# Odd rows and tables on 128 partitions, and the closing of a limit dealt over tiles, in an FFT and mixture-of-experts kernel

## The chip, the cores and the metric

The kernel runs on one core of a Trainium2 chip. The metric is the time of one launch in microseconds (us) on the device, and the figure given for a kernel is the median of its runs.

## The reference

An input x of 4 x 2496 x 256 goes through a two-dimensional Fourier transform (its real part is kept) and then through two mixture-of-experts layers of 8 experts each. The first layer gives every token to an expert under a limit of N // E tokens per expert, in the order of the logits over all tokens and experts; the second takes the best expert of each token.

```python
def _moe_ref(x, w_gate, w1, w2):
    cap = N // E
    logits = x @ w_gate
    order = np.argsort(-logits.flatten())
    for idx in order:                       # assigns token by token until all have an expert
        tok, e = (int(idx) // E, int(idx) % E)
        if assigned[tok] >= 0 or counts[e] >= cap:
            continue
        assigned[tok] = e
        counts[e] += 1
...
    for e in range(E):
        h = np.maximum(x[mask] @ w1[e], 0.0)
        out[mask] = h @ w2[e]
```

With N = 9984, D = 256, E = 8, F = 1024 the limit is 1248 tokens.

## The kernel before

**The transform.** The sequence is folded by symmetry, so that for each of the four batches b there are two loads, one of rows with an even place (partitions 0 to 127) and one of rows with an odd place (104 rows, of which the DMA takes 112 partitions: LOADED, L44). Each load is two DMAs, x (L607) and its mirrored copy (L608), of 6 x 256 floats, 6 KB, per partition. SP's queue issues them in the order even, odd, even, odd. In between it issues the tables: the cosines for the even rows (L610), the sines (L612), the cosines for the odd rows in two pieces (L614) and the sines for the odd rows (L616). The last three have 939, 936 and 1875 floats per partition and are loaded on 112 partitions too. There are two buffers: from the third load on (L606) a load waits until VectorE has added the two halves of the load two before it (L1623, the first step of `fold`). VectorE then forms the sums and differences (L1627 to L1637), TensorE multiplies (L977 for even rows, L986 for odd rows), and VectorE joins the results (`joined`, L1652 to L1678). The odd rows are used on 104 partitions (LANES) in both kernels. After the transform come the feature step, and then the assignment to experts.

**The assignment.** It goes in seven phases (0 to 6). In a phase `name` writes each token's best open expert (`best`, `hot8`); `compare` tests the tokens against 32 probes in three or four pieces (L1786, one instruction per piece), for three or four rounds; TensorE counts; at the end `accept` marks the tokens above the limit found, TensorE counts them (`new_count`), and the phase is *closed*: `subtract` (L1848) takes them from the room that is left, `shut` (L1852, L1853) closes full experts, `reopen` (L1857) gives `left_open`, `slots` (L1869, L1870) counts the closings, and `expert_of` (five instructions, L1861 to L1865) turns the count into an expert's number, for the loads of weights by SP and the splitting of weights by GpSimd. Phases 0 to 4 run before the first expert stage. Phases 5 and 6 run on VectorE *inside* the first expert stage, and the place of each step is fixed by tables keyed by the tile's number n.

**The first expert stage** has 8 experts of 10 tiles of 128 tokens, n = 0 to 79, in groups of 4, 4 and 2 tiles. Within a group, TensorE does for each tile a pair of transposes for a tile of the next group (L1192, `x_turn`) and then 24 matmuls (`result`); after the group it does the eight steps of `hidden` for the next group. ScalarE and then VectorE (L2072, `x_out`) split each transposed tile into a high and a low part. The transposes number t wait until the `x_out` of tile t - 2 is done; `hidden` of a group waits for the group's last `x_out`. VectorE's program has, for each tile, an `x_out` and behind it `routing(n)`, the steps of the assignment that belong to this tile. So a long `routing(n)` holds the next `x_out`, and that holds TensorE. During `hidden` VectorE does eight `h_out` (L2079) with the router's small steps between them.

What stands at which tile before: phase 5 is closed at n = 10, with its `name` for phase 6, `slots` and `expert_of(5)`; the compares of phase 6, first round, stand at n = 11, 12 and 13. Phase 6 is closed at n = 22, with `expert_of(6)` and `expert_of(7)`. n = 23 masks `hot8` (L2028, L2029). n = 24 computes the flag (L2034 to L2037), then a sum and a running sum over the tokens (L2039, L1874) and `tot_b`, from which TensorE makes a prefix (L1092) within tile 25. n = 25 adds the prefix to `quota` (L2044), and n = 26 and 27 turn that into positions.

Of the kernel before, what the change touches and what calls it, by code (L numbers as in the profile page):

```python
# [28 lines left out]
P = 128  # L29
B, S, D = 4, 2496, 256  # L30
N = B * S
E, F = 8, 1024
# [8 lines left out]
OR = QUARTER // OC  # L41
PARTS = ((0, 2 * EC), (2 * EC, 2 * EC + 2 * OC))
LANES = (P, OR)
LOADED = (P, 112)  # L44
NC = PARTS[1][1]
PIECE_AT = (0, 2 * EC * KQ, (2 * EC + OC) * KQ, (2 * EC + OC) * KQ + OC * KREST)
NU = 4 * B + 2
# [21 lines left out]
SERIAL = 5  # L69
# [4 lines left out]
FINAL_AT = 6  # L74
# [54 lines left out]
def group_of(n):  # L129

    e, k = divmod(n, TPE)
    gi = max(i for i in range(NG) if FIRSTS[i] <= k)
    return e * NG + gi, k - FIRSTS[gi]


PLACES_AT = STEP[FINAL_AT + 1]
ACCEPT_AT = {STEP[G + 1]: ph for G, (ph, r) in COMPARE_AT.items() if r == rounds(ph) - 1}
NEW_AT = {n + 1: ph for n, ph in ACCEPT_AT.items()}
CLOSE_AT = {n + 2: ph for n, ph in ACCEPT_AT.items()}
FIRST_COMPARE_AT = {n + 3 + c: (ph + 1, c) for n, ph in ACCEPT_AT.items() if ph + 1 < E - 1 for c in range(3)}  # L140
HOT_LAST_AT = max(CLOSE_AT) + 1
COUNTED_BEHIND = {group_of(n)[0]: ph for n, ph in NEW_AT.items() if group_of(n)[0] != group_of(n + 1)[0]}
BATCHES_AT = {PLACES_AT + 4 + b: range(b, b + 1) for b in range(BATCHES)}
PIECES = [2, 2, 1, 1, 1, 1] + [0] * (TPE - 6)
# [108 lines left out]
def build_program(nc, x, x_rev, cos_n, sin_n, const, wg1, w1a, w2a, w2a_t, wg2, wo2, w1b, w2b, out):  # L253
    ctx = ExitStack()
    with ctx, nc.allow_non_contiguous_dma("a few rows of logits"):
# [344 lines left out]
        def _(sp):  # L600
            for n, (b, h) in enumerate(loads):
# [3 lines left out]
                c0, c1 = PARTS[h]  # L605
                w = LOADED[h]  # L606
                sp.dma_start(xlow[0:w, u, 0:c1 - c0], x[b, 0:w, c0:c1]).then_inc(s_low[u], 16)  # L607
# [978 lines left out]
        def _(dve):  # L1586
            chain = Count(dve, s_dve)
            link = chain.link
# [186 lines left out]
            def name(link, src):  # L1775

                link(dve.tensor_reduce(best[:, 0:NT1], src, AX.X, ALU.max))
                if src is not log8:
                    link(dve.tensor_tensor(best[:, 0:NT1], best[:, 0:NT1], taken[:, 0:NT1], ALU.min))
                link(dve.tensor_tensor(hot8[:], src, each_e(best), ALU.is_equal))  # L1780
# [74 lines left out]
            def reopen(link):  # L1855

                link(dve.tensor_tensor(left_open[:], left[:], pen_e[:], ALU.add))  # L1857

            def expert_of(link, slot):

                link(dve.tensor_scalar(eq_f[:], slot_f[:], float(slot), None, ALU.is_equal))  # L1861
                dve.tensor_reduce(alone[:, slot:slot + 1], eq_f[:], AX.X, ALU.add)
                link(dve.tensor_tensor(opens[:], eq_f[:], cc("iota")[:, 0:E], ALU.mult))
                link(dve.tensor_reduce(id_f[:], opens[:], AX.X, ALU.add))
                dve.tensor_scalar(order_i[:, slot:slot + 1], id_f[:], float(E - 1), None, ALU.min).then_inc(s_order, 1)  # L1865

            def slots(link):

                link(dve.tensor_scalar(opens[:], left[:], 0.0, None, ALU.is_gt))  # L1869
                link(dve.tensor_tensor(slot_f[:], slot_f[:], opens[:], ALU.add))  # L1870
# [109 lines left out]
            def routing(n):  # L1980

                link = on_limit.link
                G, j = group_of(n)
                q = list_width(1)
                for b in BATCHES_AT.get(n, ()):
                    one_hots(link, BATCHES + b, b, RING, hot_q, q)
                if n - 1 in BATCHES_AT:
                    now = BATCHES_AT[n - 1]
                    dve.wait_ge(s_hot_used, BATCHES + now[-1] + 1)
                    sums = acc[:].rearrange("p (o q) -> p o q", o=2)  # L1990
                    if now[0] == 0:
                        link(dve.tensor_copy(sums, list_at()))
                    else:
                        link(dve.tensor_tensor(sums, sums, list_at(), ALU.add))
                    dve.sem_inc(s_added, len(now))
                    if now[-1] == BATCHES - 1:
                        rows(link, sums, *LISTS[1])
                        dve.sem_inc(m1.row, 1)
                if n == PLACES_AT + 5 + BATCHES:
                    tokens(link, *LISTS[1])  # L2000
                if j == 0 and G - 1 in COMPARE_AT:
                    ph, r = COMPARE_AT[G - 1]
                    step(link, ph, r)
                    if n in ACCEPT_AT:
                        accept(link, ph)
                if j == 0 and G in COMPARE_AT and COMPARE_AT[G][1]:
                    raise_table(link, *COMPARE_AT[G])
                if G in COMPARE_AT and COMPARE_AT[G][1]:
                    if j + 1 < TILES[G % NG]:
                        compare(*COMPARE_AT[G], j, j + 1)  # L2010
                    else:
                        compare(*COMPARE_AT[G], j)
                if n == GT - 1:
                    tokens(link, *LISTS[0])
                if n in CLOSE_AT:
                    ph = CLOSE_AT[n]
                    if ph not in COUNTED_BEHIND.values():
                        counted_new(link, ph)
                    subtract(link)
                    shut(link, open_log)  # L2020
                    reopen(link)
                    name(link, open_log)
                    slots(link)
                    expert_of(link, ph)
                    if G == FINAL_AT:
                        expert_of(link, E - 1)
                if n == HOT_LAST_AT:
                    link(dve.tensor_scalar(new_b[:, 0:NT1], taken[:, 0:NT1], 0.0, None, ALU.is_gt))  # L2028
                    dve.tensor_tensor(hot8[:], hot8[:], each_e(new_b), ALU.mult).then_inc(s_new, 1)  # L2029
                if n in FIRST_COMPARE_AT:  # L2030
                    ph, c = FIRST_COMPARE_AT[n]
                    compare(ph, 0, c, c + 1)
                if n == PLACES_AT:
                    dve.tensor_scalar(surs[:, E:2 * E], alone[:], 1.0, None, ALU.not_equal)  # L2034
                    link(dve.tensor_tensor(surs[:, 0:E], cnt[:], left[:], ALU.subtract))
                    link(dve.tensor_reduce(move[:], surs, AX.X, ALU.max))
                    dve.tensor_scalar(flag[:], move[:], 0.0, None, ALU.is_gt).then_inc(s_flag, 1)  # L2037
                    dve.wait_ge(s_given, E)
                    link(dve.tensor_tensor(A, A, hot8[:].rearrange("p j e -> p e j"), ALU.add))  # L2039
                    running(link)  # L2040
                    slot_base(link, 1)
                if n == PLACES_AT + 1:
                    dve.wait_ge(s_pre, 2)
                    link(dve.tensor_tensor(quota[:], quota[:], bank[7][:, 160:160 + E], ALU.add))  # L2044
                    dve.sem_inc(s_prefixed, 1)
                if n == PLACES_AT + 2:
                    positions(link, 0)
                if n == PLACES_AT + 3:
                    positions(link, 1)
# [186 lines left out]
            with dve.If(open_ == 1):  # L2236
# [19 lines left out]
                with dve.Fori(0, E - 1) as ph:  # L2256
                    n = [0]
# [215 lines left out]
```

## Time and profile before

| quantity | value |
|---|---|
| runs | 1317.27, 1310.38, 1316.09 us |
| median | 1316.09 us |
| the profiled execution: its own time | 1311.51 us |
| its span in the profile | 1309.7 us |
| TensorE busy | 1242.3 us (95%) |
| VectorE busy | 734.2 us (56%) |
| ScalarE busy | 334.8 us (26%) |
| GpSimd busy | 511.9 us (39%) |
| mean granted TensorE clock | 0.936 of full speed |

A row of a timeline gives an instruction's start and length in us; brackets behind it give the idle time of its engine ahead of it and what ended that. The tables by windows give for each stretch the busy time of every engine, the granted clock of TensorE, and what the DMA engines moved.

### The profile page before, as it was taken

The numbers are of one execution on the slowest core, as the hardware profiler recorded it, in microseconds if no ns is written. First come the engines' busy times: TensorE is split into PE (matmuls) and PEld (weight loads), VectorE is DVE, ScalarE is ACT, GpSimd is POOL, SyncE is SP. The second block draws the span as 40 slices with busy tenths as digits, with TensorE's granted clock in tenths as the row PEclk, the third lists the DMA queues.
The fourth block names the chain that finished last, engine by engine and source line by source line (L and its number), as shares of the span: only waits on it lengthen the run. The fifth ranks groups of instructions, "written<-read, shape, count | busy, mean of one in ns | idle before, by whom it ended". The sixth has DMA issues, their size and how long they took to land.

```text
span 1309.7 us, 30048 instructions
## 1 busy us (share of the span) xinstructions
PE 1242.3 (95%) x10052; PEld 1162.7 (89%) x10053; DVE 734.2 (56%) x2028; ACT 334.8 (26%) x830; POOL 511.9 (39%) x531
## 2 busy tenths in 40 slices
PE   7996888899898999999999989999999999999996
PEld 4785888689797888899989889999999999999995
DVE  5977888775767766754544537334333443344332
ACT  0043010232232333333333322222222222222221
POOL 0000023354646565556565634313542343445411
PEclk8997555699999999999999999999999999999998
DMA  9947232132222213131322122211322121322110
GB/s 293 270 139 250 74 122 66 29 117 73 70 69 73 65 48 98 42 104 53 101 77 77 64 83 75 76 44 36 107 80 76 48 96 46 106 76 69 48 44 18
DMA packets 64105, 114.69 MB, mean 88 GB/s; under 512 B 7737, under 2 KB 47682, under 8 KB 64017
## 3 DMA queue, kind: packets, MB, share of 16 engines
q1 hardware_dynamic: 40512, 71.15, 17.1%
q0 software_dynamic: 11808, 31.03, 7.3%
q10 hardware_dynamic: 11696, 11.36, 3.2%
q8 instruction: 51, 0.84, 0.3%
q14 instruction: 38, 0.30, 0.1%
HBM read 80.36 MB, written 34.45 MB: 88 GB/s over the span
## 4 chain that ended last, share of the span: by engine, by line
PE 80%; DVE 12%; DMA 4%; issue 2%; ACT 1%; SPq 0%; POOL 0%; ACTq 0%; DVEq 0%; POOLq 0%
PE bank L1180 23%; PE bank L1182 23%; PE bank L1181 23%; DMA arena<-in_x_rev 2%; PE bank L1039 2%; PE bank L1056 2%; PE bank L1331 1%; DVE arena L1786 1%; PE bank L986 1%; PE bank L1192 1%; PE bank L1111 1%; DMA spectrum<-arena 1%; PE bank L977 1%; PE bank L1008 1%; DVE hT_low L2079 1%
## 5 line engine op out<-in xcount | busy, mean ns | idle before, releaser
L1180 PE MATMUL bank<-weights_high,hT_high 128*128 (+2 forms) x1328 | 388.8, 293 | 0.1
L1182 PE MATMUL bank<-weights_high,hT_low 128*128 (+2 forms) x1328 | 379.1, 285 | 0.0
L1181 PE MATMUL bank<-weights_low,hT_high 128*128 (+2 forms) x1328 | 378.7, 285 | 0.0
L1180 PE MATMUL bank<-xT_high,weights_high 128*128 128x256 f32 (+2 forms) x1072 | 333.9, 311 | 5.1 <-DVE xT_low L2072 4.4
L1182 PE MATMUL bank<-xT_high,weights_low 128*128 128x256 f32 (+2 forms) x1072 | 330.6, 308 | 0.0
L1181 PE MATMUL bank<-xT_low,weights_high 128*128 128x256 f32 (+2 forms) x1072 | 329.6, 307 | 0.0
L1180 PEld LDWEIGHTS bank<-weights_high,hT_high 128*128 128x128 f32 x1328 | 251.3, 189 | 0.4 <-DVE hT_low L2406 0.3
L1182 PEld LDWEIGHTS bank<-weights_high,hT_low 128*128 128x128 f32 x1328 | 251.1, 189 | 0.0
L1181 PEld LDWEIGHTS bank<-weights_low,hT_high 128*128 128x128 f32 x1328 | 250.6, 189 | 0.0
L1180 PEld LDWEIGHTS bank<-xT_high,weights_high 128*128 128x128 f32 x1072 | 204.0, 190 | 18.8 <-DVE xT_low L2072 5.1
L1182 PEld LDWEIGHTS bank<-xT_high,weights_low 128*128 128x128 f32 x1072 | 203.2, 190 | 11.3
L1181 PEld LDWEIGHTS bank<-xT_low,weights_high 128*128 128x128 f32 x1072 | 203.2, 190 | 9.9
L2406 DVE SCALAR_TENSOR_TENSOR hT_low<-bank,hT_high 128x512 fp32r<-128x512 f32 x172 | 118.8, 691 | 149.6 <-ACT hT_high L1556 149.5
L1556 ACT ACTIVATE hT_high<-bank 128x512 fp32r<-128x512 f32 x172 | 102.9, 598 | 377.2 <-PE bank L1182 377.2
L897 POOL DMA_INDIRECT out_y<-arena,tokb x86 | 84.6, 983 | 279.5 <-DVE tokb L2421 269.1
L2079 DVE SCALAR_TENSOR_TENSOR hT_low<-bank,hT_high 128x512 fp32r<-128x512 f32 (+1 forms) x192 | 112.5, 588 | 132.8 <-ACT hT_high L1468 131.2
L761 POOL DMA_INDIRECT arena<-spectrum,idxe x80 | 80.4, 1005 | 176.2 <-PE bank L1192 158.8
L1468 ACT ACTIVATE hT_high<-bank 128x512 fp32r<-128x512 f32 (+1 forms) x192 | 99.6, 519 | 136.4 <-PE bank L1182 136.2
L2418 DVE TENSOR_SCALAR arena<-bank,gate_tok 128x256 f32<-128x256 f32 x86 | 41.6, 484 | 148.6 <-PE bank L1182 148.6
L743 POOL TENSOR_TENSOR weights_low<-raw,weights_high 128x512 fp32r<-128x512 f32 x72 | 96.0, 1333 | 57.6 <-DVE arena L1786 27.1
L770 POOL DMA_INDIRECT middle<-arena,place_i x80 | 83.0, 1037 | 44.9 <-issue 23.2
L1476 ACT COPY arena<-bank 128x272 f32<-128x272 f32 x80 | 30.8, 386 | 183.5 <-PE bank L1182 183.5
(282 smaller groups left out, 1399.1 us busy)
## 6 DMA issues: line engine op xcount, KB each, us to landing
arena<-middle ACTq DMA_DIRECT2D x43, 258.0 KB
spectrum<-arena SPq DMA_DIRECT2D x39, 256.0 KB, 3.0
arena<-in_w2a_t SPq DMA_DIRECT2D x8, 1024.0 KB, 5.0
raw<-in_w1a SPq DMA_DIRECT2D x8, 1024.0 KB, 5.2
raw<-in_w2a SPq DMA_DIRECT2D x8, 1024.0 KB, 5.6
raw<-in_w1b SPq DMA_DIRECT2D x8, 1024.0 KB, 5.0
raw<-in_w2b SPq DMA_DIRECT2D x8, 1024.0 KB, 5.6
arena<-in_x SPq DMA_DIRECT2D x4, 768.0 KB, 5.2
```

The costliest lines, as they stand in the source:

```text
L743: pool.tensor_tensor(low, src, high.bitcast(F32), ALU.subtract).then_inc(m.split, 1)
L761: pool.indirect_dma_start(xg4[u], None, spectrum, bass.IndirectOffsetOnAxis(idxe[s][:, k:k + 1], 0)).then_inc(m.got[u], 16)
L770: pool.indirect_dma_start(middle, bass.IndirectOffsetOnAxis(place_i[gi][:, j:j + 1], 0), rows1[:, FIRSTS[gi] + j, 0:ROW], None, bounds_che ...
L897: pool.indirect_dma_start(out, bass.IndirectOffsetOnAxis(tokb[j][:], 0), yb[j], None, bounds_check=N - 1, oob_is_err=False).then_inc(m2.se ...
L1180: pe.matmul(out_, a[0], b[0], start=start, stop=False)
L1181: pe.matmul(out_, a[0], b[1], start=False, stop=False)
L1182: return pe.matmul(out_, a[1], b[0], start=False, stop=stop)
L1468: act.activation(hT_split[0][:, f, 0:w], bank[2 + (gi * FCH + f) % 3][:, 0:w], ACT.Relu).then_inc(m.h_high, 1)
L1556: act.activation(hT_split[0][:, q * FCH // HB:(q + 1) * FCH // HB, 0:W2], bank[H_BANKS[q]][:].rearrange("p (f n) -> p f n", n=W2), ACT.Rel ...
L2079: dve.scalar_tensor_tensor(out=hT_split[1][:, f, 0:w], in0=bank[2 + (gi * FCH + f) % 3][:, 0:w], scalar=0.0, in1=hT_split[0][:, f, 0:w].bi ...
L2406: dve.scalar_tensor_tensor(out=lo, in0=bank[H_BANKS[q]][:].rearrange("p (f n) -> p f n", n=W2), scalar=0.0, in1=hi.bitcast(F32), op0=ALU.m ...
L2418: dve.tensor_scalar(yb[j], bank[5 + j][:, 0:D], gt[:, :, 0:1].rearrange("p a b -> p (a b)"), None, ALU.mult)
```

## The change

Four things are changed. LOADED is 128 in place of 112 partitions for the odd rows, so that x, its mirror and the odd tables are loaded on all partitions; the arithmetic stays on 104. The closing of phase 5 is dealt out: `subtract`, `shut` and `reopen` stay at n = 10; `name` goes to n = 11, ahead of the first compare; `slots` to n = 14, behind that tile's compare; `expert_of(5)` to n = 21. Phase 6 leaves out `reopen` (whose result nobody reads any more), has `name` at n = 23 and `slots` at n = 24, and `expert_of(6)` and `expert_of(7)` at n = 25. The flag moves from n = 24 to n = 25, behind these and ahead of the wait for the prefix.

```diff
-LOADED = (P, 112)
+LOADED = (P, P)
...
+SLOTS_AT = (min(CLOSE_AT) + 4, max(CLOSE_AT) + 2)
...
                     subtract(link)
                     shut(link, open_log)
-                    reopen(link)
+                    if ph + 1 < E - 1:
+                        reopen(link)
+                if n - 1 in CLOSE_AT:
                     name(link, open_log)
+                if n in SLOTS_AT:
                     slots(link)
-                    expert_of(link, ph)
-                    if G == FINAL_AT:
-                        expert_of(link, E - 1)
+                if n == PLACES_AT - 3:
+                    expert_of(link, SERIAL)
                 if n == HOT_LAST_AT:
                     link(dve.tensor_scalar(new_b[:, 0:NT1], taken[:, 0:NT1], 0.0, None, ALU.is_gt))
...
-                if n == PLACES_AT:
+                if n == PLACES_AT + 1:
+                    for slot in range(E - 2, E):
+                        expert_of(link, slot)
                     dve.tensor_scalar(surs[:, E:2 * E], alone[:], 1.0, None, ALU.not_equal)
                     link(dve.tensor_tensor(surs[:, 0:E], cnt[:], left[:], ALU.subtract))
                     link(dve.tensor_reduce(move[:], surs, AX.X, ALU.max))
                     dve.tensor_scalar(flag[:], move[:], 0.0, None, ALU.is_gt).then_inc(s_flag, 1)
+                if n == PLACES_AT:
                     dve.wait_ge(s_given, E)
```

Here CLOSE_AT = {10: 5, 22: 6}, SERIAL = 5, PLACES_AT = 24, HOT_LAST_AT = 23, E = 8. Line numbers of the changed kernel are higher than before by 1, and by 6 in `stage1`.

VectorE's queue at tiles 10 to 13 (expert 1, first group), before. L2072 is `x_out`, here of tiles 15 and 16; `arena` holds the open logits, `hot8` and the probes' results.

```order
L1848 TENSOR_TENSOR left<-left,cnt 128x8
L1852 TENSOR_SCALAR pen_e<-left 128x8
L1853 TENSOR_TENSOR arena<-arena,pen_e 128x624
L1857 TENSOR_TENSOR left_open<-left,pen_e 128x8
L1777 TENSOR_REDUCE best<-arena 128x78
L1779 TENSOR_TENSOR best<-best,taken 128x78
L1780 TENSOR_TENSOR arena<-arena,best 128x624
L1869 TENSOR_SCALAR opens<-left 128x8
...
L1865 TENSOR_SCALAR order_i<-id_f 128x1
L2072 TENSOR_TENSOR xT_low<-bank,xT_high 128x2x128
L1786 TENSOR_TENSOR arena<-best,arena 128x768
L2072 TENSOR_TENSOR xT_low<-bank,xT_high 128x2x128
```

The same place in the changed kernel:

```order
L1849 TENSOR_TENSOR left<-left,cnt 128x8
L1853 TENSOR_SCALAR pen_e<-left 128x8
L1854 TENSOR_TENSOR arena<-arena,pen_e 128x624
L1858 TENSOR_TENSOR left_open<-left,pen_e 128x8
L2078 TENSOR_TENSOR xT_low<-bank,xT_high 128x2x128
L1778 TENSOR_REDUCE best<-arena 128x78
L1780 TENSOR_TENSOR best<-best,taken 128x78
L1781 TENSOR_TENSOR arena<-arena,best 128x624
L1787 TENSOR_TENSOR arena<-best,arena 128x768
L2078 TENSOR_TENSOR xT_low<-bank,xT_high 128x2x128
L1787 TENSOR_TENSOR arena<-best,arena 128x896
```

Four instructions in place of fourteen stand ahead of the `x_out` of tile 15; the three of `name` stand now between the `x_out` of tiles 15 and 16, and seven are gone from here.

VectorE's queue at tiles 22 and 23 of the changed kernel (expert 2, end of the first group); before, L1857, `name`, `slots` and two `expert_of` (16 instructions in all) stood between the last of the first four rows and the `x_out`:

```order
L1843 TENSOR_REDUCE cnt<-bank 128x8
L1849 TENSOR_TENSOR left<-left,cnt 128x8
L1853 TENSOR_SCALAR pen_e<-left 128x8
L1854 TENSOR_TENSOR arena<-arena,pen_e 128x624
L2078 TENSOR_TENSOR xT_low<-bank,xT_high 128x2x128
L1778 TENSOR_REDUCE best<-arena 128x78
L1780 TENSOR_TENSOR best<-best,taken 128x78
L1781 TENSOR_TENSOR arena<-arena,best 128x624
L2031 TENSOR_SCALAR new_b<-taken 128x78
L2032 TENSOR_TENSOR arena<-arena,new_b 128x624
```

The `x_out` of tile 27, for which the next `hidden` waits, stands ahead of `name` now.

SP's queue at the start, before; in the changed kernel each 112 is 128 and the order is the same:

```order
L607 DMA arena<-in_x 128x1536
L608 DMA arena<-in_x_rev 128x1536
L610 DMA arena<-in_cos 128x1878
L607 DMA arena<-in_x 112x1536
L608 DMA arena<-in_x_rev 112x1536
L612 DMA arena<-in_sin 128x1878
L614 DMA arena<-in_cos 112x939
L614 DMA arena<-in_cos 112x936
L616 DMA arena<-in_sin 112x1875
L607 DMA arena<-in_x 128x1536
```

No DMA moved here; seven of the first thirteen grew by 16 partitions.

## Rows read from the trace of the kernel before

**Rows 1.** The page: the chain that ended last, by engine

```profile
PE 80%; DVE 12%; DMA 4%; issue 2%; ACT 1%; SPq 0%; POOL 0%; ACTq 0%; DVEq 0%; POOLq 0%
```

**Rows 2.** The same chain in order of time, first 90 us: start, us, what

```profile
2.94 12.50 DMA arena<-in_x_rev
...
17.62 16.96 DMA arena<-in_x_rev
...
55.64 6.62 PE bank L986 x48
```

**Rows 3.** Timeline of VectorE, 0 to 60 us

```profile
27.47 0.47 DVE L1664 TENSOR_TENSOR arena<-arena,bank 128x311 f32<-128x311 f32 x1
29.07 1.76 DVE L1623 TENSOR_TENSOR arena<-arena 128x1536 f32<-128x1536 f32 x1 [1.12 <-DMA arena<-in_x_rev]
...
34.61 1.76 DVE L1623 TENSOR_TENSOR arena<-arena 104x1536 f32<-104x1536 f32 x1 [1.91 <-DMA arena<-in_x_rev]
```

**Rows 4.** Windows: stretch, busy by engine, clock, DMA share, GB/s

```profile
5.00:7.00 2.00, 2.00 (x10) 0.88 (x9) 0.00 (x0) 0.00 (x0) 0.00 (x0) 1.00 1.06 439
...
11.00:13.00 2.00, 2.00 (x6) 1.41 (x7) 0.28 (x1) 0.00 (x0) 0.00 (x0) 0.74 1.00 252
...
25.00:27.00 2.00, 2.00 (x17) 2.00 (x16) 0.94 (x3) 0.00 (x0) 0.00 (x0) 1.00 1.02 418
...
31.00:33.00 2.00, 1.12 (x3) 0.82 (x4) 1.70 (x2) 0.00 (x0) 0.00 (x0) 0.86 0.98 248
```

**Rows 5.** Timeline of TensorE, 0 to 60 us

```profile
18.76 5.09 PE L977 MATMUL bank<-arena 128*128 128x313 f32 x12 [2.68 <-DMA arena<-in_sin]
```

**Rows 6.** Timeline of TensorE, tiles 11 to 13 and the hidden step behind

```profile
340.22 0.38 PE L1192 MATMUL bank<-cst,arena 128*128 128x128 f32 x2
...
350.33 0.66 PE L1192 MATMUL bank<-cst,arena 128*128 128x128 f32 x2 [3.46 <-DVE xT_low L2072]
...
354.93 0.39 PE L1180 MATMUL bank<-xT_high,weights_high 128*128 128x512 f32 x1
```

**Rows 7.** Timeline of VectorE, tiles 10 and 11

```profile
340.11 1.22 DVE L1848 TENSOR_TENSOR left<-left,cnt 128x8 f32<-128x8 f32 x1
...
343.93 0.80 DVE L1777 TENSOR_REDUCE best<-arena 128x78 f32<-128x624 f32 x1
...
346.70 0.79 DVE L1869 TENSOR_SCALAR opens<-left 128x8 f32<-128x8 f32 x1
...
349.77 0.41 DVE L2072 TENSOR_TENSOR xT_low<-bank,xT_high 128x256 fp32r<-128x256 f32 x1
350.10 1.61 DVE L1786 TENSOR_TENSOR arena<-best,arena 128x768 bf16<-128x768 f32 x1
```

**Rows 8.** Timeline of VectorE, tiles 21 to 23

```profile
415.26 0.42 DVE L2072 TENSOR_TENSOR xT_low<-bank,xT_high 128x256 fp32r<-128x256 f32 x1 [0.74 <-ACT xT_high L1460]
...
418.64 1.15 DVE L1857 TENSOR_TENSOR left_open<-left,pen_e 128x8 f32<-128x8 f32 x1
...
423.18 0.16 DVE L1861 TENSOR_SCALAR eq_f<-slot_f 128x8 f32<-128x8 f32 x1
...
423.91 0.41 DVE L2072 TENSOR_TENSOR xT_low<-bank,xT_high 128x256 fp32r<-128x256 f32 x1
```

**Rows 9.** Timeline of TensorE, first hidden step behind tile 23

```profile
424.38 0.50 PE L1180 MATMUL bank<-xT_high,weights_high 128*128 128x512 f32 x1 [3.29 <-DVE xT_low L2072]
```

**Rows 10.** Timeline of ScalarE: first hidden step behind tile 13, third behind 23

```profile
356.51 0.60 ACT L1468 ACTIVATE hT_high<-bank 128x512 fp32r<-128x512 f32 x1 [1.00 <-PE bank L1182]
...
430.41 0.60 ACT L1468 ACTIVATE hT_high<-bank 128x512 fp32r<-128x512 f32 x1 [0.80 <-PE bank L1182]
```

**Rows 11.** Windows of one us, behind the first wait and in tile 25

```profile
352.00:353.00 1.00, 1.00 (x6) 1.00 (x6) 1.00 (x3) 0.00 (x0) 0.70 (x2) 0.50 0.77 135
...
444.00:445.00 1.00, 0.00 (x0) 0.00 (x0) 1.00 (x1) 0.00 (x0) 0.69 (x2) 1.00 0.03 8
```

**Rows 12.** Timeline of VectorE, first step behind the positions

```profile
453.32 0.39 DVE L2079 SCALAR_TENSOR_TENSOR hT_low<-bank,hT_high 128x224 fp32r<-128x224 f32 x1 [1.95 <-ACT hT_high L1468]
```

## The prediction

> **What bounds the kernel now.** I read the chain that ended last first [rows 1]: 80% of it is TensorE, 12% VectorE, 4% DMA. Most of the span is TensorE at work, so an edit pays only where TensorE, or what feeds it, stands still. The diff touches two such places: the loads of the first 35 us, and VectorE's queue in the first expert stage between tiles 10 and 27.
>
> At the start the chain has two long pieces, both the landing of an odd x_rev: 12.50 us from 2.94, 16.96 us from 17.62 [rows 2]. The second ends in VectorE's first addition for odd batch 1 at 34.61; ahead of it VectorE stood 1.91 us, and ahead of the even batch 1 at 29.07 it stood 1.12 us, both for DMA [rows 3]. From 34.61 VectorE has no gap that a load makes, and from 55.64 the chain is TensorE's [rows 2]. So the landing of the odd batch 1 sets the end of the transform. The windows say why it is late [rows 4]: while 128-partition loads are moved the DMA engines give 439 and 418 GB/s, while 112-partition loads are moved 252 and 248 GB/s, with the engines busy (share about 1.0) in all four. An odd load is slower although it is smaller.
>
> In the expert stage I read TensorE's waits. There are three above 1 us in tiles 10 to 27. At 350.33, the transposes of tile 17 waited 3.46 us for the x_out of tile 15 [rows 6], which came behind 9.66 us of routing, from 340.11 to 349.77 [rows 7]. At 424.38, the hidden step waited 3.29 us for the x_out of tile 27 [rows 9], at 423.91 [rows 8]. In tile 25 TensorE stood 1.5 us for tot_b, of which the window from 444 to 445 is a part without any matmul [rows 11].
>
> Each of the two long waits has a second cost. Behind the first, the granted clock is 0.50, the 1.2 GHz level [rows 11]: transposes and result of tile 13 took 354.93 - 350.33 = 4.60 us, against 3.25 us for a tile at full clock (340.22 to the next pair at 343.47) [rows 6]; 1.35 us more. Behind the second, three hidden steps were done by the start of ScalarE at 430.41, 6.03 us after 424.38 [rows 9, 10]; at full clock ScalarE starts 1.58 us after the first matmul (354.93 [rows 6] to 356.51 [rows 10]) and a step takes 1.40 us (0.60 of work and 0.80 idle [rows 10]), 4.4 us in all; 1.65 us more. The shorter wait in tile 25 left the clock at 1.00 [rows 11].
>
> **Loads, part by part.** The odd x and mirror of one batch are 2 x 112 x 6 KB = 1.38 MB now and 1.57 MB after. At 252 GB/s that is 5.5 us, at 418 GB/s 3.8 us: 1.7 us less, and the same again for batch 1 (5.5 at 248 against 3.8). The odd tables, 3750 floats per partition, are 1.68 MB now and 1.92 MB after: 6.7 against 4.6 us. The even batch 1 would land 1.7 + 2.1 = 3.8 us earlier, the odd batch 1 some 5.5 us earlier, near 29.1. The other end of the cost is that the rate stays at 250 GB/s: then 0.63 MB more until that landing cost 2.5 us. I take the high rate, since the only thing in which the slow loads of x differ from the fast ones, at 6 KB per partition both, is the number of partitions.
>
> VectorE becomes the limit before the whole 5.5 us are had. Its joined step ahead of the even batch 1 ends at 27.9 [rows 3], behind TensorE's sine group, which waited 2.68 us for a table queued behind the odd batch 0 [rows 5]; this group starts some 1.5 us earlier, so VectorE is free at 26.4, where the even batch 1 has landed (25.3). Its three steps take 3.6 us (1.76 [rows 3] and twice 0.9), and the odd batch 1 is begun at 30.0 to 30.3 in place of 34.61: **4.4 us**. The later loads come 4 us ahead of use already and move with their issue, which waits for these additions. SP's order is unchanged, so nothing in its queue is passed; the blanks of middle behind it start earlier by the same.
>
> By the Trainium skill, "DMA: Bandwidth & Descriptors", section "Why a DMA increments its semaphore by 16 and not by 1", a DMA is dealt over the largest number of engines up to 16 that divides its partitions: 112 and 128 both give 16, seven and eight rows each, so that by this rule alone the odd loads would be an eighth dearer; that is the second rival. By the same page, section "Where 436 GB/s comes from", HBM gives a core some 358 GB/s; the trace disagrees over 2 us (439 and 418 [rows 4]), and at 358 the first term would be about 1 us smaller.
>
> **Tiles 10 to 13.** The routing of tile 10 keeps subtract, shut and reopen, 340.11 to 343.93 [rows 7]. The x_out of tile 15 then comes at 343.9, not 349.77, and TensorE's transposes of tile 17, due at 346.87 (350.33 - 3.46), do not wait. The next x_out (tile 16) stands behind name, 343.93 to 346.70, and the first compare, 1.0 to 1.6 us [rows 7]; with its own place at 344.3 that is 348.1 to 348.9. The compare of 896 adds 1.1, and the x_out of tile 17 ends at 349.8 to 350.8. TensorE needs it when tile 13 is done, 346.87 + 3.25 = 350.1 [rows 6]. I take 0.4 us of wait left, too short to lower the clock by the wait of tile 25 [rows 11]. So 3.46 + 1.35 - 0.4 = **4.4 us**. slots (two instructions) at tile 14 stand in a group where no x_out is due for two tiles: nothing.
>
> **Tiles 21 to 23.** expert_of(5) at tile 21 is five instructions, 0.73 us when free (423.18 to 423.91 [rows 8]) and 2 us when locked. VectorE idled 0.74 us there [rows 8], so the x_out of tile 26 slips by 0 to 1.2 us. The routing of tile 22 is cnt, subtract and shut, from 415.6 to 418.64 now (L1857 follows them [rows 8]); the x_out of tile 27 ends by 419.1 to 420.3. TensorE is done with tile 23 at 424.38 - 3.29 = 421.1. The wait goes wholly, with its clock: 3.29 + 1.65 = **4.9 us**. Behind it VectorE has name (2.77 us at tile 10 [rows 7]) and two instructions of 1.7 us, to 423.6 or at worst 424.8; TensorE wants the first h_out for the fourth hidden step, three steps of 1.40 behind 421.1, at 425.3: nothing, or a few tenths. The expert numbers come later but not late: SP reads number 5 only behind the weights of slot 4, whose second half waits for a splitting of about tile 25, and the number is written at tile 21; 6 and 7 follow one and two experts later.
>
> **Tiles 24 and 25.** Ahead of tot_b two instructions stand in place of four, but the first of them takes the same lock that the first had (1.21 us): 0.15 us earlier, at most 1.2. I take **0.2**. At tile 25 two expert_of and the flag, 14 instructions, are put ahead of quota and of both position steps: 2 x 0.73 + 0.6 = 2.1 us. They are hidden by VectorE's 1.95 us of idle time ahead of the h_out at 453.32 [rows 12], and TensorE wants that one only for its fourth short hidden step, 0.8 us later. Cost nothing to 1 us. The reopen left out at tile 22 is within the sum.
>
> Sum: 4.4 + 4.4 + 4.9 + 0.2 = 13.9 us. The profiled execution took 1311.51 us, so 1297.6. Its time is near the low one of the runs (1310.38, against 1316.09 and 1317.27); taken from the median 1316.09 it is 1302.2. I give 1300 for the median after.
>
> **The rivals.**
>
> *The odd loads keep 250 GB/s,* because what slows them is where the odd data lie and not the partitions. For it: source and columns differ too, and the bytes grow by a seventh. Against: even loads of the same shape per partition are fast, before and behind. It gives +2.5 in place of -4.4: 1311.5 + 2.5 - 9.5 = 1304.5, or 1309 from the median.
>
> *VectorE stays late in the expert stage.* Small steps there take 1.2 us where a free one takes 0.16 (L1848 [rows 7], L1861 [rows 8]), when GpSimd splits weights beside them. If three more of the steps moved to tiles 11 and 12 meet that, at 0.9 each, the x_out of tile 17 ends near 353, TensorE waits 2.5 us more and may fall to the half clock, 1.35 more. That gives 1297.6 + 3.9 = 1301.5, or 1306 from the median. By the Trainium skill, "SBUF — State Buffer", section "Who interferes with whom", VectorE and GpSimd share one pair of ports as an exclusive lock held for an instruction; the 1.22 us for eight elements [rows 7] agree.
>
> *Slower: the pile at tile 25.* Each of its 14 steps meets a lock, 14 x 1.22 = 17 us. The positions then end at 468, 15 us after the h_out at 453.32 was due; TensorE can bear 0.8 and stands 14.5, and comes back at half clock, 1.7 more. 16.2 against 13.9 gained: 1313.8. It turns to a loss from 12.9 us of lateness on. Against: GpSimd has only two additions per tile, each good for one lock, so 3 us is the likely worst.
>
> *The change does not do what it says:* the waits go, but TensorE finds the same time elsewhere (gathers, weights) later. Against: its next waits, the start of the second stage, hang on its own last work. It would give about 1309.
>
> **How the numbers follow.** Forecast 0.68, odd loads slow 0.10, VectorE late 0.16, no effect 0.04, pile 0.02. The range runs from 1294 (1297.6, less 1 for the runs' spread and 2.5 for all bounds at their good end) to 1308 (the late case from the median, with some of the slow loads). A difference under 0.5%, 6.6 us, is about what a measurement of this kernel cannot tell from none. The forecast and nearly all of the late case lie beyond it, and half of the slow loads: faster 0.87, same 0.10, slower 0.03.
>
> **What would show it.** In the profile after: no window of the first 35 us under some 350 GB/s while the queue is full; the first addition of odd batch 1 near 30.2; no wait of TensorE for x_out above 1 us at tiles 13 to 23, and no window at clock 0.50 there; the wait for tot_b near 1.3 us; the h_out behind tile 27 without a wait of TensorE. Wrong I would be if the odd loads still move at 250 GB/s, or if TensorE waits over 2 us before the hidden step behind tile 13 or tile 27.

## The result, and the profile after

The changed kernel took 1299.37 us (median of 4 runs, 1298.05 to 1300.99) against 1315.18 us before (4 runs, 1310.38 to 1317.27): a ratio of 0.989, with an interval of 0.987 to 0.992. It is faster by 1.1%. The profiled executions are 1299.08 us after (span 1297.3) and 1311.51 us before, 12.4 us apart; the medians are 15.8 us apart, because the profiled execution of before was near its fastest. The working goes by the 12.4.

The page of the kernel after. The chain by engine [rows 1] has hardly changed its shares, TensorE 81% where it had 80%:

```profile
span 1297.3 us, 30051 instructions
PE 81%; DVE 11%; DMA 4%; issue 2%; ACT 1%; SPq 0%; POOL 0%; DVEq 0%; ACTq 0%; POOLq 0%
```

**The start.** The chain in order of time, after (start, us, what), which answers to [rows 2]. The first landing lasts 10.20 us where it was 12.50, the second ends at 15.39 + 13.50 = 28.89, where it was 34.58:

```profile
3.01 10.20 DMA arena<-in_x_rev
15.39 13.50 DMA arena<-in_x_rev
36.12 8.29 PE bank L987 x48
```

VectorE's timeline after, for the first addition of odd batch 0, the end of the joined step, even batch 1 and odd batch 1; it answers to [rows 3]:

```profile
13.23 1.76 DVE L1624 TENSOR_TENSOR arena<-arena 104x1536 f32<-104x1536 f32 x1 [2.33 <-DMA arena<-in_x_rev]
...
24.32 0.47 DVE L1665 TENSOR_TENSOR arena<-arena,bank 128x311 f32<-128x311 f32 x1
24.70 1.75 DVE L1624 TENSOR_TENSOR arena<-arena 128x1536 f32<-128x1536 f32 x1
...
28.91 1.76 DVE L1624 TENSOR_TENSOR arena<-arena 104x1536 f32<-104x1536 f32 x1 [0.58 <-DMA arena<-in_x_rev]
```

The even batch no longer waits for its load. The odd one does, by 0.58 us, so the load is still the last to come, not VectorE.

The windows of before and then of after, 3 to 25 us (columns as in [rows 4]): 322 GB/s became 418, with the DMA engines busy in both.

```profile
3.00:25.00 22.00, 16.91 (x55) 9.96 (x54) 10.69 (x12) 0.84 (x2) 0.00 (x0) 0.84 1.02 322
```

```profile
3.00:25.00 22.00, 19.16 (x79) 12.32 (x78) 12.70 (x18) 0.84 (x2) 0.00 (x0) 0.92 1.01 418
```

TensorE's timeline after, where [rows 5] show 18.76 for the sine group:

```profile
15.61 5.09 PE L978 MATMUL bank<-arena 128*128 128x313 f32 x12 [2.09 <-DMA arena<-in_sin]
...
36.12 8.29 PE L987 MATMUL bank<-arena 104*128 104x157 f32 x48 [2.01 <-DVE arena L1664]
...
50.59 6.54 PE L987 MATMUL bank<-arena 104*128 104x157 f32 x48
```

The odd group of batch 1 begins 5.70 us earlier than the 41.82 of before, but takes 8.29 us and not 6.62: the granted clock in the window from 38 to 40 us is 0.50, the 1.2 GHz level. The odd group of batch 2, 55.64 before [rows 2], begins at 50.59: 5.05 us are left.

**The expert stage.** VectorE's timeline after, tiles 10 to 13, which answers to [rows 7]. Between the shutting of the limit and the following steps the x_out of tiles 15, 16 and 17 (L2078) now each find a place:

```profile
337.64 1.15 DVE L1858 TENSOR_TENSOR left_open<-left,pen_e 128x8 f32<-128x8 f32 x1
338.83 0.42 DVE L2078 TENSOR_TENSOR xT_low<-bank,xT_high 128x256 fp32r<-128x256 f32 x1
...
341.60 1.57 DVE L1787 TENSOR_TENSOR arena<-best,arena 128x768 bf16<-128x768 f32 x1
343.10 0.41 DVE L2078 TENSOR_TENSOR xT_low<-bank,xT_high 128x256 fp32r<-128x256 f32 x1
343.43 1.85 DVE L1787 TENSOR_TENSOR arena<-best,arena 128x896 bf16<-128x896 f32 x1
345.20 0.41 DVE L2078 TENSOR_TENSOR xT_low<-bank,xT_high 128x256 fp32r<-128x256 f32 x1
```

TensorE's timeline after, the hidden step behind tile 13 [rows 6] and the one behind tile 23 [rows 9]. 3.46 us of waiting has become 0.65, 3.29 has become none:

```profile
345.67 0.50 PE L1181 MATMUL bank<-xT_high,weights_high 128*128 128x512 f32 x1 [0.65 <-DVE xT_low L2078]
...
411.76 0.40 PE L1181 MATMUL bank<-xT_high,weights_high 128*128 128x512 f32 x1
```

The windows after, behind each of the two; the clock is 1.00 where it was 0.50 [rows 11]:

```profile
346.00:347.00 1.00, 1.00 (x6) 0.82 (x5) 0.63 (x1) 0.00 (x0) 1.00 (x1) 1.00 0.00 0
412.00:413.00 1.00, 1.00 (x6) 0.84 (x5) 0.81 (x1) 0.34 (x1) 0.89 (x1) 1.00 0.54 90
```

All waits of TensorE for other engines from 300 to 460 us, after (total us, times, longest us); before, the same list was 3.5 and 3.3 for xT_low, 1.5 for tot_b, 0.4 for passes:

```profile
PE bank L1093 <- DVE tot_b L1876: 1.4, 1, 1.4
PE bank L1181 <- DVE xT_low L2078: 0.7, 1, 0.7
PE bank L1242 <- DVE passes L1804: 0.4, 2, 0.2
PE bank L1181 <- DVE hT_low L2085: 0.3, 1, 0.3
```

VectorE's timeline after, tile 25: the 14 instructions run from 431.94 to 434.69; the h_out behind the positions has lost its 1.95 us of idle time [rows 12]:

```profile
431.60 0.42 DVE L2078 TENSOR_TENSOR xT_low<-bank,xT_high 128x256 fp32r<-128x256 f32 x1
431.94 0.16 DVE L1862 TENSOR_SCALAR eq_f<-slot_f 128x8 f32<-128x8 f32 x1
...
434.69 0.15 DVE L2050 TENSOR_TENSOR quota<-quota,bank 128x8 f32<-128x8 f32 x1
...
439.89 0.39 DVE L2085 SCALAR_TENSOR_TENSOR hT_low<-bank,hT_high 128x224 fp32r<-128x224 f32 x1
```

**The second stage's start.** About 1 us is lost there that was not in the prediction. TensorE's waits from 740 to 830 us, after:

```profile
PE bank L1332 <- issue: 4.5, 1, 4.5
PE bank L1332 <- DMA arena<-middle: 1.0, 1, 1.0
PE bank L1181 <- DVE hT_low L2412: 0.6, 2, 0.4
```

Before, L1331 (the same line) waited 4.9 us for nothing shown and not for a DMA. A second profiled execution of the same changed kernel (experiment 9) has this list:

```profile
PE bank L1332 <- issue: 4.8, 1, 4.8
PE bank L1242 <- DVE kinds_up L2121: 0.2, 1, 0.2
```

The wait comes and goes between executions, 0.6 to 1.2 us long: eight of the fourteen profiled executions of this study have it. Two of the eight (`even_split_112_16` with 0.7 us and `even_112_from_batch_1` with 1.0, experiments 3 and 5) have the closings of the kernel before. So the dealt closing is not needed for it. Whether it makes it more frequent, these few executions do not say.

**The sum.** How much earlier the same matmul of TensorE begins, by its place in the order, before less after:

| by | us earlier | gained there |
|---|---|---|
| odd group of batch 2 | 5.05 | 5.05 |
| first hidden step behind tile 13 | 9.26 | 4.2 |
| the matmul behind the third hidden step after tile 23 | 14.3 | 5.1 |
| the matmul on `tot_b`, in tile 25 | 14.1 | -0.2 |
| transposes behind tile 27 | 13.4 | -0.7 |
| second stage's start | 12.5 | -0.9 |
| end | 12.4 | -0.1 |

### The profile page after: what moved, and what is told of

Read it like the earlier page. It is cut to its first block, busy times and chain, and to the rows that moved or that the text cites. A ratio compares the mean times of both kernels' runs of the same rounds, so it can differ in the third digit from the quotient of the medians.

```text
span 1297.3 us, 30051 instructions
## 1 busy us (share of the span) xinstructions
PE 1238.4 (95%) x10052; PEld 1159.4 (89%) x10053; DVE 733.1 (57%) x2027; ACT 335.0 (26%) x830; POOL 512.1 (39%) x531
## 4 chain that ended last, share of the span: by engine, by line
PE 81%; DVE 11%; DMA 4%; issue 2%; ACT 1%; SPq 0%; POOL 0%; DVEq 0%; ACTq 0%; POOLq 0%
PE bank L1181 23%; PE bank L1183 23%; PE bank L1182 23%; PE bank L987 2%; PE bank L1040 2%; DMA arena<-in_x_rev 2%; PE bank L1057 2%; PE bank L1332 1%; DVE arena L1787 1%; PE bank L978 1%; PE bank L1193 1%; PE bank L1112 1%; DMA spectrum<-arena 1%; DVE hT_low L2085 1%; PE bank L1009 1%
```

## Experiments

The theory was that the start and the expert stage give separate gains. At the start the number of partitions sets the rate of a load. In the expert stage a wait of TensorE costs itself and the half clock behind it. The rivals: where the odd data lie sets the rate; the waits that go come back elsewhere.

### 1 and 2: each half alone

`loads_only` is the kernel before with one line changed:

```diff
-LOADED = (P, 112)
+LOADED = (P, P)
```

> The kernel before with one edit: 128 in place of 112 partitions for the odd rows and tables; the closings stay where they were. Theory (two independent gains that add): the two windows of odd loads run near 420 GB/s, the odd batch 1 is begun near 28.9 us as in the changed kernel, the transposes of the expert stage come some 5.1 us earlier, and both waits of VectorE's x_out stay (3.4 and 3.3 us): ratio 0.996, gain 5 us. Rival (the queue is fed earlier by something else in the change): the landing stays near 34.6 us and the ratio is 1.000.

`closing_only` is the kernel after with the opposite line.

> The changed kernel with 112 partitions put back for the odd loads. Theory: the first 35 us are those of the kernel before, the waits at tiles 13 and 27 shrink to 0.7 us and nothing with their half clock: gain 9 us less what the second stage's start gives back (1 us), ratio 0.9935. Rival (the gains are not additive, as the closing's gain depends on the earlier start): a gain of 4 to 5 us, ratio 0.9965.

Measured: loads alone 1308.10 us (1305.03 to 1309.64), ratio 0.995 (0.993 to 0.997). Closing alone 1304.43 us (1303.33 to 1305.71), ratio 0.992 (0.990 to 0.994). The shortfalls of the ratios from 1, 0.0050 and 0.0081, add to 0.0131; both together gave 0.0107, and 0.0123 in experiment 9, which agree within the intervals. That one half takes from the other does not show; the intervals, some 2.5 us to either side of each ratio, would hide a microsecond or two of it.

With the loads alone, VectorE's first addition of odd batch 1 comes as in the full change, and all waits of the expert stage are as before:

```profile
28.92 1.76 DVE L1623 TENSOR_TENSOR arena<-arena 104x1536 f32<-104x1536 f32 x1 [0.48 <-DMA arena<-in_x_rev]
```

```profile
PE bank L1192 <- DVE xT_low L2072: 3.5, 1, 3.5
PE bank L1180 <- DVE xT_low L2072: 3.3, 1, 3.3
PE bank L1092 <- DVE tot_b L1875: 1.5, 1, 1.5
PE bank L1241 <- DVE passes L1803: 0.4, 2, 0.2
```

With the closing alone that addition comes at 34.07, and the waits are those of the full change. Its profile also sizes the spread of 112-partition loads: with the very loads of before, the even batch 1 began at 28.29, not 29.07, and TensorE's sine group at 17.94, not 18.76. The third execution whose loads up to that table are those of before, experiment 5, has it earlier still:

```profile
17.11 5.09 PE L977 MATMUL bank<-arena 128*128 128x313 f32 x12 [3.65 <-DMA arena<-in_sin]
```

### 3 to 5: is it the number of partitions?

`even_split_112_16` is the kernel before with each even load of x and of its mirror in two pieces, so that it is the even data that goes over 112 partitions:

```diff
-                sp.dma_start(xlow[0:w, u, 0:c1 - c0], x[b, 0:w, c0:c1]).then_inc(s_low[u], 16)
...
+                for r0, r1 in ((0, 112), (112, w))[0:2 - h]:
+                    sp.dma_start(xlow[r0:r1, u, 0:c1 - c0], x[b, r0:r1, c0:c1]).then_inc(s_low[u], 16)
```

> The kernel before, with each even load of x and of its mirror issued as two DMAs, rows 0 to 111 and rows 112 to 127; the same bytes, 16 small DMAs more. Theory (a DMA over 112 partitions is slow, whatever it loads): the windows of even loads fall from 418 to 440 GB/s to 300 or less, and the even batch 1 is begun 1 to 3 us later than at 29.07. Rival (the odd data or their buffers are slow, not the count): the even windows stay near 420 GB/s and the even batch 1 is begun within 0.5 us of 29.07.

`odd_104` is the changed kernel with `LOADED = (P, 104)`, the smallest load that the odd half needs.

> The changed kernel with the odd loads on 104 partitions, the number that is used. Theory (the rate is set by how the count falls on the 16 DMA engines and the ports, not by bytes): slower than 128 partitions though a fifth fewer bytes are moved, because 104 is no multiple of 16; windows of odd loads at 250 GB/s or less, the odd batch 1 begun at 34 us or later, time 5 to 12 us above the changed kernel. Rival (bytes count): the odd batch 1 begun before 28.9 us.

`even_112_from_batch_1` is the kernel before, with even loads of 112 partitions from batch 1 on; it leaves out 16 rows of those even loads.

```diff
-                w = LOADED[h]
+                w = LOADED[h] if h or b == 0 else 112
```

> The kernel before, with the even x and mirror of batches 1 to 3 loaded on 112 partitions only (rows 112 to 127 keep those of batch 0, so 16 rows of each even load are left out and the output is not the reference's). No small DMAs are added. Theory (a DMA over 112 partitions is slow, whatever it loads): the windows from 23 to 27 us fall from 418 to about 250 GB/s, and the even batch 1 is begun 0.7 to 1.5 us later than at 29.07 though 0.2 MB fewer are moved. Rival (the two-piece run was slow for its 16-row pieces alone): those windows stay near 420 GB/s and the even batch 1 is begun 0.4 us earlier.

Measured: the split took 1319.33 us (one run), 4 us above the kernel before beside it (1315.38, seven runs), on which it is built; its windows from 3 to 25 us show 307 GB/s, and the even batch 1 began at 31.44. But the 16-row pieces are a second difference (a window from 7 to 9 us has 155 GB/s, where the kernel before has 404), so this run alone does not settle it.

`odd_104` took 1309.33 us (one run), 10 us above the changed kernel, and its odd batch 1 began at 37.58, though it moves a fifth less for each odd load than 128 partitions do. Its window of the odd batch 0:

```profile
9.00:13.00 4.00, 3.41 (x14) 2.20 (x12) 1.84 (x3) 0.42 (x1) 0.00 (x0) 1.00 1.05 242
```

In the changed kernel the same four microseconds carry 428 GB/s. From 17 to 25 us this run has 232 GB/s at a DMA share of 0.87, so on 104 partitions a part of the loss goes with engines that stand idle, unlike on 112.

The clean test is the third, with no small pieces. The windows of the even x of batch 1, in this kernel and then in the kernel before:

```profile
23.00:27.00 4.00, 4.00 (x32) 4.00 (x32) 1.98 (x6) 0.00 (x0) 0.00 (x0) 1.00 1.04 295
```

```profile
23.00:27.00 4.00, 4.00 (x29) 3.78 (x28) 1.81 (x5) 0.00 (x0) 0.00 (x0) 1.00 1.00 391
```

An even load on 112 partitions moves at 295 GB/s, with the engines as busy (from 25 to 27 us, 295 against the 418 of [rows 4]). So the partitions set the rate and not the place of the data. The timing that I expected of it failed, however. The even batch 1 was begun at 27.57, earlier than the 29.07 of before, because the 112-partition loads ahead of it ran faster than in the profiled execution of before (the sine group at 17.11 against 18.76), and because it carries an eighth fewer bytes. At 1314.06 us against 1313.93 for the kernel before (one run each) it shows no loss. The rate of loads on 112 partitions lies between about 240 and 295 GB/s in these traces (240 from 29 to 31 us in the kernel before, 295 here). Why it varies stays open, and so does why fewer partitions are slower at all: only 104, 112 and 128 were run.

### 6 and 7: what a late x_out costs

Behind the shutting of tile 22 VectorE gets additions into a scratch tile, in the changed kernel:

```diff
+                    else:
+                        for _ in range(4):
+                            link(dve.tensor_tensor(work[:, 0:E*NT1], first78[:], first78[:], ALU.add))
```

> The changed kernel with four more additions over 624 elements (results unused) on VectorE in tile 22, ahead of the x_out of tile 27: 4 x 0.84 = 3.4 us. TensorE wants that x_out at 411.76 and has it at 409.84, so the wait should be near 1.5 us. Theory (a wait of that length keeps TensorE at 2.4 GHz, as the 1.4 us in tile 25 did): the hidden steps behind it are as long as before, cost 1.5 us. Rival (any wait above 1 us at this place brings the half clock): 1.5 + 1.65 = 3.2 us.

With six of them in place of four:

> As with four, but six additions, 5.0 us: a wait near 3.2 us. Theory (a wait as long as the one taken away costs its length and 1.65 us more at 1.2 GHz): TensorE's matmuls behind it come 4.9 us later than in the changed kernel. Rival (the slow matmuls behind tile 23 had another cause, as GpSimd's or the DMA's load there): 3.2 us later.

Measured: 1302.85 and 1304.32 us (one run each). The additions took 1.08 us each where I had reckoned on less, 4.31 us for four; x_out began at 413.78, and at 415.21 with six. So the short wait of 1.5 us that the first of the two was to make did not come about, and whether such a wait keeps the full clock at this place is not shown by it. TensorE's timeline of the first, and the windows behind the wait in the second:

```profile
414.26 0.50 PE L1181 MATMUL bank<-xT_high,weights_high 128*128 128x512 f32 x1 [2.38 <-DVE xT_low L2081]
```

```profile
415.00:417.00 2.00, 1.31 (x3) 1.13 (x4) 1.90 (x5) 0.00 (x0) 1.62 (x2) 0.50 0.31 107
417.00:419.00 2.00, 2.00 (x6) 1.54 (x6) 1.93 (x3) 0.34 (x1) 1.99 (x2) 0.50 0.18 49
```

Four additions: 2.4 us of waiting and 1.7 more of half clock behind it. Six: 4.1 and 2.6, which is 6.7 us in all where I had expected 4.9. The second cost of a wait, which the prediction had worked out from rows of before (1.65 behind 3.29), came with both waits made here, and it is not a fixed sum. That the slow matmuls behind tile 23 had another cause than the wait is refuted with it: in the changed kernel, without a wait, they run at full clock.

### 8: the numbers put back ahead of tot_b

```diff
-                if n == PLACES_AT + 1:
+                if n == PLACES_AT:
                     for slot in range(E - 2, E):
                         expert_of(link, slot)
```

> The changed kernel with the flag and expert_of(6) and (7) put back to tile 24, ahead of the running sum: 14 instructions, about 2.7 us, ahead of tot_b. Theory (tot_b is what TensorE waits for in tile 25): the wait grows from 1.4 to 4.1 us, with the half clock behind it, cost 4 to 4.5 us; the small wait behind tile 27 (0.3 us) goes. Rival (hidden): no change.

Measured: 1301.96 us. TensorE's timeline:

```profile
433.15 0.17 PE L1093 MATMUL bank<-tot_b,tri_b 128*128 128x8 bf16 x1 [3.38 <-DVE tot_b L1876]
```

The wait is 3.4 us and not 1.4, the window from 434 to 436 us is at 0.50, and the later matmuls come 3.1 us later (2.8 behind tile 27; the span ends 2.9 later). I had expected a wait of 4.1 and a cost of 4 to 4.5; the 14 instructions took 2.0 us here and not 2.7. So the place of the last two numbers and the flag, one tile later, is worth 2.9 us against the place one tile earlier; this is what the 0.7 us paid at tiles 25 to 27 buys.

### 9 to 12: again, and two edits more

`after_again` is the changed kernel once more. `compares_11_13` puts the second and third compare of the first limit together at tile 13, so that tile 12 has none. `fold_behind_joined` moves one fold of VectorE at the start, so that TensorE's odd group of batch 1 is released sooner. `both_more` has both.

```diff
-FIRST_COMPARE_AT = {n + 3 + c: (ph + 1, c) for n, ph in ACCEPT_AT.items() if ph + 1 < E - 1 for c in range(3)}
+FIRST_COMPARE_AT = {n + 3 + at: (ph + 1, a, z) for n, ph in ACCEPT_AT.items() if ph + 1 < E - 1 for at, a, z in ((0, 0, 1), (2, 1, 3))}
...
-        FOLDS_AT = {2: (2, 3), 4: (4,), 6: (5,), 8: (6,), 11: (7,)}
+        FOLDS_AT = {2: (2,), 3: (3,), 4: (4,), 6: (5,), 8: (6,), 11: (7,)}
```

> The changed kernel once more, beside the version below: ratio 0.989 as before. Where the wait of 1.0 us for the first own load of the second stage (DMA arena<-middle) belongs to the kernel it comes again; where it is a matter of the single execution it may be absent.

> The changed kernel with two more moves: the addition of the odd batch 1 behind VectorE's joined step 3 in place of ahead of it, and the first compares of phase 6 at tiles 11 (one piece) and 13 (two pieces) in place of 11, 12, 13. Theory: the start gains 0.7 us (the next limit there is TensorE's own work, 0.75 us behind), the wait behind tile 13 (0.7 us) goes: 1.4 us below the changed kernel, ratio 0.988 to before. Rival (the second piece at tile 13 makes the first h_out late): the wait moves to the hidden steps, gain 0.7 us or none.

> The changed kernel with only the compares of phase 6 dealt otherwise: one piece at tile 11, none at 12, two at 13. Theory: the x_out of tile 17 ends 1.9 us earlier, the wait of 0.7 us behind tile 13 is gone, and the h_out behind it, 0.5 us late on VectorE, is not waited for. Rival: a wait for hT_low of 0.5 us in its place.

> The changed kernel with only the addition of the odd batch 1 moved behind joined step 3. Theory: TensorE's odd group of batch 1 starts at 35.4 in place of 36.12 after a wait of 1.3 in place of 2.0 us, stays at 2.4 GHz and takes 6.6 in place of 8.3 us, but the odd group of batch 2 then waits for VectorE, so that only 0.7 us are left by 57 us. Rival (the half clock comes for the shorter wait too): the group takes 8.3 us and 0.7 us are left as well; the two differ in the clock of the windows 36 to 42.

Measured, on one chip: again 1298.21 us (1297.75 to 1298.81), ratio 0.988 (0.986 to 0.990); both 1297.11 us (1296.44 to 1297.38), ratio 0.987 (0.985 to 0.989); compares 1297.57 and fold 1298.09 us (one run each). `both_more` is the fastest median of the study, 1.1 us below the changed kernel run beside it; the two sets of four runs do not overlap, but the intervals of the ratios do, so I count it as a likely gain and not as a settled one.

The compares: the 0.7 us for x_out goes, and most of it comes back as a wait of the places (L1242) for passes:

```profile
PE bank L1093 <- DVE tot_b L1876: 1.4, 1, 1.4
PE bank L1242 <- DVE passes L1804: 1.0, 3, 0.6
PE bank L1181 <- DVE hT_low L2085: 0.3, 1, 0.3
```

Measured from the transposes in tile 13 on, TensorE's first hidden step behind tile 13 comes 0.8 us earlier than in `after_again`, and 13 us later 0.4 us of that are left.

The fold corrects a reading of my own. TensorE's odd group of batch 1, in the kernel with the fold and then in `after_again`:

```profile
35.25 6.64 PE L987 MATMUL bank<-arena 104*128 104x157 f32 x48 [1.25 <-DVE arena L1638]
```

```profile
35.97 6.62 PE L987 MATMUL bank<-arena 104*128 104x157 f32 x48 [1.99 <-DVE arena L1664]
```

With the fold the clock stays at 1.00, as expected. But the unchanged order stayed at 1.00 too in this execution, after a wait of 1.99 us. At the odd group of batch 2 (49.17) the fold gives 0.6 us against `after_again` (49.79) and 1.4 against the first profile of the changed kernel (50.59). In the whole time no gain shows: 1298.09 us against 1298.21. The start was the same code in seven profiled executions: five ran that group at the half clock (waits of 1.85, 1.92, 1.98, 2.01 and 2.20 us), two did not (1.99 and 2.60 us). With the fold, none of two. So the half clock there is likely, not certain; whether the fold prevents it, two executions are too few to say.

## Why the prediction was right, and where not

The forecast was 1300 us from a sum of 13.9; the median was 1299.4 and the profiled difference 12.4. The causes are those that were named. Point by point:

- **The rate of the odd loads** (250 GB/s raised to that of 128 partitions): right. 418 GB/s over 22 us, odd batch 1 at 28.91 with a landing forecast near 29.1. The sign that no window of the first 35 us would be under some 350 GB/s came up to 27 us only; behind that the windows of 2 us have 194 to 341 GB/s, but at DMA shares of 0.77 to 0.93, so the engines were not full there. The rival in which the place of the data sets the rate falls with the changed kernel itself, whose odd data lie where they lay, and with experiment 5. By the Trainium skill, "DMA: Bandwidth & Descriptors", section "Why a DMA increments its semaphore by 16 and not by 1", 112 and 128 partitions are both dealt over 16 engines; the trace agrees as far as that the engines are equally busy, and shows that it does not make the rates equal. (The prediction says an eighth dearer by this rule; 128 partitions for 112 are a seventh more. And the rival that it calls the second stands first in its list.) By the same page, section "Where 436 GB/s comes from", HBM gives a core some 358 GB/s; 418 over 22 us is above it, and the first term needed no cut.
- **VectorE becomes the limit before the whole 5.5 us are had**: this step failed. It rested on the sine group starting "some 1.5 us earlier"; it started 3.15 us earlier (15.61 against 18.76). Odd batch 0 alone came 2.24 us earlier, where the text had 1.7, and the sine table followed it after 2.38 us in place of 3.29, though it is loaded on 128 partitions in both kernels; what shortened that second piece no run separates. Of the 3.15, up to 1.65 is the spread of the old loads (17.94 in `closing_only`, 17.11 in experiment 5). VectorE was free at 24.70 and not at 26.4. It then waited 0.58 us for the load, which so stayed the last to come, and odd batch 1 began at 28.91, not at 30.0 to 30.3: 5.70 us and not 4.4.
- **4.4 us at the start**: 5.05 measured, because a second miss ran against the first. I did not look at TensorE's odd group of batch 1, which waited 2.01 us and ran at half clock, 1.67 us longer. That took only 0.65 from the 5.70, since before the next odd group had waited 0.87 us, and after does not.
- **Tiles 10 to 13**: 4.4 forecast, 4.2 measured. The wait left, at the hidden step behind tile 13 as forecast, was 0.65 us and not 0.4; the clock stayed at 1.00. The row of before with which the text argues that a short wait leaves the clock up, 444 to 445 us, lies within that wait; the windows behind it, up to 447 us, are at 1.00 too.
- **Tiles 21 to 23**: 4.9 forecast, 5.1 measured at the third hidden step, the wait and its clock both gone; 0.2 us of it are lost again by the matmul on tot_b, which the text had as "nothing, or a few tenths".
- **Tiles 24 and 25**: +0.2 forecast, -0.7 measured. The gain ahead of tot_b is 0.12 (1.51 to 1.39). The 14 instructions took 2.75 us, not 2.1, and one position step (L1889) 1.79 us where it was 0.81, so the 1.95 us of cover were used up and 0.26 us of waiting for h_out came out; where the rest of the 0.7 went I did not trace. It is within the 0 to 1 us that the text gave as its cost, but the sum had it at nothing. The pile of 14 locks did not come.
- **The second stage's start**: not in the sum, about -1.0 us up to the end in this execution. `after_again` has no such wait, seven other profiled executions have it.
- **VectorE stays late**: it did not. The rival with waits that find themselves elsewhere fell with experiment 2, apart from the 0.4 us of the compares in experiment 11.

The sum of the terms was 1.5 us too large for the profiled pair and 1.9 too small for the medians. The forecast of 1300 lay between the two bases, and neither miss shows in it: a time so close to the forecast is partly errors that cancel (measured less forecast: +0.65 at the start, -0.2 at tiles 10 to 13, 0 at tiles 21 to 23, -0.9 at tiles 24 to 27, -1.0 behind).

## What to carry to other kernels

- When loads are what the start waits for, read GB/s beside the DMA share, shape by shape. Here loads on 112 partitions moved some 240 to 295 GB/s against 418 on 128, at the same busy share, so loading 14% more bytes landed the data 5.7 us sooner.
- Price a wait of TensorE with what the clock does behind it (1.7 us behind 2.4, 2.6 behind 4.1), and remove long waits even at the cost of a short one: 0.7 us paid at tiles 25 to 27 against 2.9 us in experiment 8.
- When a load lands earlier, follow every group down the chain, not only the one that the load releases: the gain of 5.7 us shrank to 5.05 two groups later.

## What was not expected of the hardware

- Waits of almost equal length left different clocks. Before, 1.65 us at 31.88 was followed by a group at half clock (8.29 us for 24 matmuls, 6.60 us after the change), and 1.65 us at 41.82 was not. At the start of the changed code 1.85 us was followed by the half clock and 2.60 us was not.
- Loads of one kind differ between executions: on 112 partitions the sine table was there for the group at 18.76 in one, 17.94 in another and 17.11 in a third. On 128 partitions, all nine executions lie between 15.47 and 15.77.
- The first load of middle for the second stage was issued at 780.72 and used at 785.13, 4.4 us, against 3.2 us before (794.41 to 797.65). TensorE waited for it in eight of the fourteen profiled executions, with either version of the closings. What lengthens it is open; no run here tells it apart.
